# GpSimd takes the last decay level of keys and queries in a chunked gated linear attention with two expert layers

## The chip, the cores and the metric

The kernel runs on one core of a Trainium2 chip: TensorE (matmuls, weight loads beside them), VectorE, ScalarE, GpSimd, and SyncE, whose queue issues the loads. All arithmetic is fp32. The metric is the device time of one execution in microseconds; the median of several executions counts.

## The reference, cut to what matters

```python
def _attn_ref(q, k, v, alpha):                     # 4 x 8 heads, 768 steps, 48 wide
    for t in range(S):
        state = alpha[:, :, t, :, None] * state + np.einsum('bhd,bhe->bhde', k[:, :, t], v[:, :, t])
        y[:, :, t] = np.einsum('bhd,bhde->bhe', q[:, :, t], state)

x = attn_out.transpose(0, 2, 1, 3).reshape(B * S, H * D)   # 3072 x 384
x = _moe_ref(x, ...)        # soft mixture: 8 experts, 32 slots, 384 -> 1024 -> 384, relu
return _moe2_ref(x, ...)    # 384 -> 2048 -> 384, elu
```

The change lies in the attention alone.

## The kernel before

Two heads form a pair: their 48 rows lie at partitions 0 and 64, the 768 steps along the free dimension. There are 16 pairs, and 12 chunks of 64 steps in each. Within a chunk the decay between two steps is built by halving: at level L (blocks of 1, 2, 4, 8, 16, 32 steps) the keys of every first block are multiplied by the product of the decays of the block behind it, and the queries of every second block by that of the block before it. After each level TensorE makes a round of score products (round0 to round5, 48 weight loads and 48 matmuls each: fp32 goes in two passes), and VectorE picks from PSUM, under a mask, the scores that this level completes (copy_predicated). The last level, 32 steps, leaves the keys scaled to the end of their chunk and the queries from its start: from these come the chunks' states and the part of the output that crosses chunks.

The block products of the decays, T of levels 1 to 6, each from the one before, are made by GpSimd (totals_of, L1202; the products are all recorded at L1233); the first of them reads al, the loaded decays. The buffers K, Q and T exist twice, by the pair's parity; al, kr and qr once.

The order of each engine is written by hand, as a body per turn j. In it pair L = j is late (levels 4 to 6), E = j + 1 early (levels 1 to 3), N = j + 2 begins. TensorE's body (L471): round4(L), round1(E) (two rounds), inter(j - 1), round5(L), round2(E), keys_back(L) (six 128 x 128 transposes of the keys, L421), round3(E), outer_products(L), round0(N), intra(L). VectorE's body (L1009): pick3(L), level4(L), first_keys(E), diagonal(E), the scan of j - 1, pick4(L), level5(L), pick1(E) twice, level2(E), level6(L), level3(E), pick2(E), first_queries(N). A level is two products, keys and then queries; all products of VectorE are recorded at L870, picks at L890, score matmuls at L358. Bodies -1 to 1 are written out, 2 to 13 run as a loop of two bodies (an even and an odd one), 14 and 15 are written out again.

The edges around the change: level6 (L991) waits for round5 of its pair, since that round reads the keys which it overwrites. keys_back (L414) waits for its keys; inter (L455) for its queries, which go to a buffer of their own, qf, whose other half ScalarE copies (L709). level3 waits for round2 of its pair, round3 for the level 3 queries. ScalarE's copy of the last scores (L722) also starts when round 5 is done. GpSimd's totals_of(n) waits for al of pair n and, before each level of T, for the keys and queries of pair n - 2 that read the same buffer.

```python
def level6(i, par):                                           # VectorE
    dve.wait_ge(totals, TOTALS * i + 5)
    dve.wait_ge(k_late, 3 * i + 2)
    dve.wait_ge(r_late, 2 * i + 2)                            # round5 of the pair
    block_scale(K[par], K[par], T[par][4], 32, 0).then_inc(k_late, 1)
    dve.wait_ge(q_late, 3 * i + 2)
    later(dve, y_mm, i)
    block_scale(qf, Q[par], T[par][4], 32, 1).then_inc(q_late, 1)
```

Of the kernel before, what the change touches and what calls it, by code (L numbers as in the profile page):

```python
# [24 lines left out]
ALU = mybir.AluOpType  # L25
# [48 lines left out]
def build(nc, q, k, v, alpha, phi, w1, w2, w_in, w_out, masks, ident, stacked, out):  # L74
    with ExitStack() as ctx:
# [133 lines left out]

        totals = sem("totals")  # L210
        k_odd, k_early, k_late = sem("k_odd"), sem("k_early"), sem("k_late")
        q_early, q_late, qf_even = sem("q_early"), sem("q_late"), sem("qf_even")
        r_early, r_late = sem("r_early"), sem("r_late")
        p_early, p_late, p_last = sem("p_early"), sem("p_late"), sem("p_last")
# [45 lines left out]
        @block.sync  # L260
        def _(sp):
            sp.sem_inc(out_st, 16)

            def load_rows(dst, src, i, done):

                for h in range(2):
                    sp.dma_start(dst[h * HB:h * HB + D, :], src[bass.ds(i, 1), h].rearrange("o p s -> (o p) s")).then_inc(done, 16)

            def load_v(i):

                for h in range(2):
# [12 lines left out]
            load_rows(kr, k, 0, k_ld)  # L284
            sp.dma_start(mask_sb[:], masks).then_inc(mask_ld, 16)
            sp.dma_start(id_sb[:], ident).then_inc(id_ld, 16)
            load_v(0)
            sp.dma_start(stk_sb[:], stacked).then_inc(consts_ld, 16)
            sp.dma_start(phi_sb[:], phi_d).then_inc(consts_ld, 16)

            def body(j):

                E, N = j + 1, j + 2
                later(sp, totals, TOTALS * E + 1)
                sp.wait_ge(k_early, 3 * E + 1)
                sp.wait_ge(q_early, 4 * E + 1)
                load_rows(al, alpha, N, al_ld)
                sp.wait_ge(k_odd, E + 1)
                sp.wait_ge(r_early, 5 * E + 2)
                load_rows(kr, k, N, k_ld)  # L300
                sp.wait_ge(q_early, 4 * E + 2)
                load_rows(qr, q, N, q_ld)
                load_w1(E)
                if not (isinstance(j, int) and j < 0):
                    sp.wait_ge(intra_mm, j + 1)
                    load_v(E)

            for j in (-1, 0, 1):
                body(j)
            with sp.Fori(0, (NP - 4) // 2) as m:  # L310
                body(2 * m + 2)
                body(2 * m + 3)
            load_w1(NP - 1)
            sp.wait_ge(intra_mm, NP - 1)
            load_v(NP - 1)
            sp.dma_start(w1a[:, NP:N1A, :], w1_d[:, NP:N1A, :]).then_inc(w1a_ld, 16)

            sp.wait_ge(tr_mm, NP)
            sp.wait_ge(q_late, 3 * NP)
            sp.wait_ge(qf_even, NP)  # L320
            sp.dma_start(w2a[:, 24:32, :], w2_d[:, 24:32, :]).then_inc(w2a_ld, 16)
            sp.wait_ge(y_mm, NP)
            sp.dma_start(w1b[:], w1_d[:, N1A:24, :]).then_inc(w1b_ld, 16)
            sp.dma_start(w2c[:, 2:8, :], w2_d[:, 58:64, :]).then_inc(w2c_ld, 16)
            for g in range(2):
                sp.wait_ge(lt_mm, g + 1)
                for n0, n1 in (((0, 6), (6, 12)), ((12, 18), (18, 24)))[g]:
                    sp.dma_start(w2a[:, n0:n1, :], w2_d[:, n0:n1, :]).then_inc(w2a_ld, 16)
            sp.wait_ge(l_mm, 2)
            sp.dma_start(w2c[:, 0:2, :], w2_d[:, 56:58, :]).then_inc(w2c_ld, 16)  # L330
            sp.wait_ge(mix_pe, 2)
            for n in range(0, 24, 8):
                sp.dma_start(w2b[:, n:n + 8, :], w2_d[:, 32 + n:40 + n, :]).then_inc(w2b_ld, 16)
            sp.wait_ge(h1_mm, 4)
            sp.dma_start(wi_sb[:], wi_d).then_inc(wi_ld, 16)
            for x in range(4):
                sp.dma_start(wo_sb[:, 4 * x:4 * x + 4, :], wo_d[:, 4 * x:4 * x + 4, :]).then_inc(wo_ld[x], 16)
            with sp.Fori(0, NBLK) as n:
                sp.wait_ge(acc_act, 2 * n + 2)
                sp.wait_ge(acc_dve, 2 * n + 2)  # L340
                sp.dma_start(out_d[bass.ds(n, 1)].rearrange("o p a d -> (o p) a d"), o_sb[:]).then_inc(out_st, 16)
            sp.wait_ge(out_st, 16 + 16 * NBLK)
# [3 lines left out]
        def _(pe):  # L346
# [50 lines left out]

            def round4(i, par):

                pe.wait_ge(k_late, 3 * i + 1)  # L400
                pe.wait_ge(q_late, 3 * i + 1)
                pe.wait_ge(p_late, 2 * i + 1)
                pe.sem_inc(pe_go, 1)
                score_round(R4_AT, K[par], Q[par], 16, 1, r_late)

            def round5(i, par):

                pe.wait_ge(k_late, 3 * i + 2)
                pe.wait_ge(q_late, 3 * i + 2)
                pe.wait_ge(p_late, 2 * i + 2)  # L410
                pe.sem_inc(pe_go, 1)
                score_round(R5_AT, K[par], Q[par], 32, 1, r_late)

            def keys_back(i, par):  # L414

                if isinstance(i, int) and i == 0:
                    pe.wait_ge(id_ld, 16)
                pe.wait_ge(k_late, 3 * i + 3)
                later(pe, y_ev, 2 * i)
                for cp in range(CC):  # L420
                    mm = pe.transpose(ps[:, KT_BANK + cp // 4, (cp % 4) * P:(cp % 4 + 1) * P], K[par][:, cp * P:(cp + 1) * P], id_sb[:])  # L421
# [33 lines left out]
            def inter(i):  # L455

                pe.wait_ge(intra_mm, i + 1)
                pe.wait_ge(st_done, i + 1)
                pe.wait_ge(q_late, 3 * i + 3)
                pe.wait_ge(qf_even, i + 1)  # L460
                pe.sem_inc(pe_go, 1)
                for cp in range(CC):
# [227 lines left out]
        def _(act):  # L690
# [17 lines left out]

            def even_queries(i, par):  # L709

                act.wait_ge(q_late, 3 * i + 2)
                later(act, y_mm, i)
                src, dst = (t[:].rearrange("p (c two l) -> p c two l", two=2, l=HALF)[:, :, 0, :] for t in (Q[par], qf))
                nc.scalar.copy(dst, src).then_inc(qf_even, 1)
# [147 lines left out]
        def _(dve):  # L862
# [42 lines left out]
            def first_queries(i, par):  # L905
# [3 lines left out]
                dve.wait_ge(q_ld, 32 * i + 32)  # L909
                later(dve, r_late, 2 * i - 2)  # L910
                later(dve, qf_even, i - 1)
                later(dve, q_late, 3 * i - 3)
                mul(split(Q[par], 1)[:, :, 0, 0], split(qr, 1)[:, :, 0, 0], split(al, 1)[:, :, 0, 0]).then_inc(q_early, 1)
                dve.wait_ge(totals, TOTALS * i + 1)
                mul(split(Q[par], 1)[:, :, 1, 0], split(qr, 1)[:, :, 1, 0], T[par][0][:]).then_inc(q_early, 1)
# [67 lines left out]
            def level5(i, par):  # L983

                dve.wait_ge(totals, TOTALS * i + 4)
                dve.wait_ge(k_late, 3 * i + 1)
                block_scale(K[par], K[par], T[par][3], 16, 0).then_inc(k_late, 1)
                dve.wait_ge(q_late, 3 * i + 1)
                block_scale(Q[par], Q[par], T[par][3], 16, 1).then_inc(q_late, 1)

            def level6(i, par):  # L991

                dve.wait_ge(totals, TOTALS * i + 5)
                dve.wait_ge(k_late, 3 * i + 2)
                dve.wait_ge(r_late, 2 * i + 2)
                block_scale(K[par], K[par], T[par][4], 32, 0).then_inc(k_late, 1)
                dve.wait_ge(q_late, 3 * i + 2)
                later(dve, y_mm, i)
                block_scale(qf, Q[par], T[par][4], 32, 1).then_inc(q_late, 1)

            def scan(i):

# [6 lines left out]
            def body(j, par, has_p=True, has_l=True, has_e=True, has_n=True):  # L1009
# [13 lines left out]
                if has_e:  # L1023
                    pick1(E, 1 - par)
                    level2(E, 1 - par)
                if has_l:
                    level6(L, par)
                if has_e:
                    level3(E, 1 - par)
                    pick2(E, 1 - par)  # L1030
# [164 lines left out]
        def _(pool):  # L1195
# [6 lines left out]
            def totals_of(n, par):  # L1202
# [9 lines left out]
                later(pool, q_early, 4 * old + 4)  # L1212
                block_totals(T[par][1], T[par][0])
                pool.wait_ge(totals, TOTALS * n + 2)
                later(pool, k_late, 3 * old + 1)
                later(pool, q_late, 3 * old + 1)
                block_totals(T[par][2], T[par][1])
                pool.wait_ge(totals, TOTALS * n + 3)
                later(pool, k_late, 3 * old + 2)
                later(pool, q_late, 3 * old + 2)  # L1220
                block_totals(T[par][3], T[par][2])
                pool.wait_ge(totals, TOTALS * n + 4)
                later(pool, k_late, 3 * old + 3)
                later(pool, q_late, 3 * old + 3)
                block_totals(T[par][4], T[par][3])
                pool.wait_ge(totals, TOTALS * n + 5)
                later(pool, decay_done, old + 1)
# [2 lines left out]
            def block_totals(dst, src):  # L1230

                two = src[:].rearrange("p (b two) -> p b two", two=2)
                nc.gpsimd.tensor_tensor(dst[:], two[:, :, 0], two[:, :, 1], ALU.mult).then_inc(totals, 1)  # L1233

            totals_of(1, 1)
            totals_of(2, 0)
            totals_of(3, 1)
            with pool.Fori(0, (NP - 4) // 2) as m:
                totals_of(2 * m + 4, 0)
                totals_of(2 * m + 5, 1)  # L1240
            pool.wait_ge(mix_dve, 1)
            nc.gpsimd.partition_all_reduce(colmax[:], colmax_p[:], P, RMAX).then_inc(mix_pool, 1)

# [30 lines left out]
```

## Time and profile before

| what | value |
|---|---|
| median of 3 runs | 632.86 us (632.4 to 635.16) |
| the profiled execution | 635.28 us, its span 633.4 us |
| busy in the span: TensorE matmuls, weight loads | 548.1 us, 501.9 us |
| VectorE, ScalarE, GpSimd | 409.5 us, 224.3 us, 41.6 us |
| mean granted TensorE clock | 0.997 of full speed |
| bodies written out before the loop, loop, bodies behind it | about 0 to 96, 96 to 304, 304 to 335 us |

Times are in microseconds from the start of the span. The busy shares are means over stages with different limits; which wait ends last in the attention bodies is read from the timeline below. "Issue" is time in which an engine waited for nothing that the profile shows; on TensorE it comes at the turn of the loop and at some places within it.

### The profile page before, as it was taken

Reading aid. Unit: us, or ns where it says so; the run is one execution under the profiler, and the core shown is the slowest. Engines: PE = TensorE matmul, PEld = TensorE weight load, DVE = VectorE, ACT = ScalarE, POOL = GpSimd, SP = SyncE. Lnnn points to the kernel's source line nnn. Section 1 sums busy time; section 2 is a strip of 40 time slices with the busy share of each in tenths; the row PEclk is TensorE's granted clock in tenths of the full one; section 3 lists DMA queues with packets and bytes.
Section 4 is the critical chain, followed back from the end, with each engine's and each line's share of the span. In section 5 each row is a group of like instructions: output and inputs, shape, how many; then the busy total and the mean of one; then the engine's idle time right before and its main releaser. Section 6 shows DMA issues by size and latency. Waiting matters only on the chain.

```text
span 633.4 us, 22765 instructions
## 1 busy us (share of the span) xinstructions
PE 548.1 (87%) x9380; PEld 501.9 (79%) x9380; DVE 409.5 (65%) x703; ACT 224.3 (35%) x413; POOL 41.6 (7%) x98
## 2 busy tenths in 40 slices
PE   2699896878968969769989798799999999999997
PEld 2698885867868858769877333699999999999996
DVE  5766665656635755656653542897877777787873
ACT  1122331232313311322244221664545454454542
POOL 2101111011110110111000000000000000000000
PEclk9999999999999999999999999899999999999999
DMA  5423344233422442334216999100101010010101
GB/s 131 133 60 79 99 109 111 62 75 90 112 46 68 112 111 45 84 99 97 69 31 235 385 373 395 66 1 2 51 1 50 0 50 0 0 50 0 51 1 51
DMA packets 50060, 56.72 MB, mean 90 GB/s; under 512 B 28336, under 2 KB 41904, under 8 KB 49584
## 3 DMA queue, kind: packets, MB, share of 16 engines
q1 hardware_dynamic: 49968, 55.29, 29.5%
q8 instruction: 82, 1.34, 0.9%
q14 instruction: 10, 0.08, 0.1%
HBM read 50.56 MB, written 4.72 MB: 87 GB/s over the span
## 4 chain that ended last, share of the span: by engine, by line
PE 71%; issue 18%; DVE 6%; DMA 3%; ACT 0%; SPq 0%; DVEq 0%; POOLq 0%; POOL 0%; ACTq 0%
PE ps L358 20%; PE ps L654 11%; PE ps L655 11%; PE ps L656 11%; PE ps L451 5%; PE ps L637 3%; DMA wo_sb<-in_moe_w_out 3%; PE ps L433 3%; PE ps L421 2%; PE ps L467 2%; DVE sc L890 2%; PE ps L578 2%; DVE Q L870 1%; DVE K L870 1%; DMA kr<-in_k 1%
## 5 line engine op out<-in xcount | busy, mean ns | idle before, releaser
L358 PE MATMUL ps<-Q,K 48*64 48x32 f32 x3840 | 126.1, 291 | 43.9 <-issue 32.0
L358 PEld LDWEIGHTS ps<-Q,K 48*64 48x64 f32 x3840 | 117.8, 220 | 52.5 <-issue 52.5
L890 DVE COPY_PREDICATED sc<-mask_sb,ps 128x384 f32<-128x384 int32 x96 | 75.8, 790 | 106.5 <-PE ps L451 52.4
L654 PE MATMUL ps<-whi,ghi 128*128 128x384 f32 x384 | 129.9, 338 | 2.2 <-DVE glo L1170 2.2
L655 PE MATMUL ps<-wlo,ghi 128*128 128x384 f32 x384 | 129.6, 337 | 0.0
L656 PE MATMUL ps<-whi,glo 128*128 128x384 f32 x384 | 128.9, 336 | 0.0
L827 ACT ACTIVATE e_sb<-ps 128x512 f32<-128x512 f32 x96 | 57.5, 600 | 90.1 <-PE ps L637 90.1
L707 ACT COPY x_sb<-ps 64x576 f32 (+1 forms) x32 | 20.3, 633 | 164.6 <-PE ps L467 164.2
L655 PEld LDWEIGHTS ps<-wlo,ghi 128*128 128x128 f32 x384 | 72.6, 189 | 3.6
L654 PEld LDWEIGHTS ps<-whi,ghi 128*128 128x128 f32 x384 | 72.6, 189 | 3.6 <-issue 3.4
L656 PEld LDWEIGHTS ps<-whi,glo 128*128 128x128 f32 x384 | 72.5, 189 | 0.0
L1158 DVE SCALAR_TENSOR_TENSOR g_sb<-ps,e_sb 128x512 f32<-128x512 f32 x96 | 66.4, 692 | 3.3
L1170 DVE TENSOR_TENSOR glo<-g_sb,ghi 128x512 fp32r<-128x512 f32 x96 | 65.5, 683 | 0.1
L1153 DVE TENSOR_SCALAR e_sb<-e_sb 128x512 f32<-128x512 f32 x96 | 41.0, 427 | 35.5 <-ACT e_sb L827 34.0
L870 DVE TENSOR_TENSOR K<-K,T 128x384 f32<-128x384 f32 x80 | 49.8, 622 | 19.0 <-PE ps L358 18.9
L838 ACT CAST ghi<-g_sb 128x512 fp32r<-128x512 f32 x96 | 59.0, 614 | 4.2 <-DVE g_sb L1158 4.2
L451 PE MATMUL ps<-v_sb,sc 64*64 64x48 f32 x768 | 44.7, 300 | 2.0 <-ACT kv_sb L735 1.4
L451 PEld LDWEIGHTS ps<-v_sb,sc 64*64 64x64 f32 x768 | 42.8, 218 | 3.0 <-issue 2.7
L358 PE MATMUL ps<-qr,kr 48*64 48x32 f32 x768 | 30.0, 291 | 9.7 <-DMA kr<-in_k 8.1
L637 PE MATMUL ps<-cT,G 128*128 (+1 forms) x96 | 37.5, 392 | 0.4 <-DVE G L1145 0.4
L870 DVE TENSOR_TENSOR Q<-Q,T 128x384 f32<-128x384 f32 x64 | 37.8, 591 | 0.0
L358 PEld LDWEIGHTS ps<-qr,kr 48*64 48x64 f32 x768 | 27.2, 216 | 10.5 <-issue 10.3
(114 smaller groups left out, 557.1 us busy)
## 6 DMA issues: line engine op xcount, KB each, us to landing
w1a<-in_moe_w SPq DMA_DIRECT2D x16, 512.0 KB, 4.9
al<-in_alpha SPq DMA_DIRECT2D x32, 144.0 KB, 2.9
qr<-in_q SPq DMA_DIRECT2D x32, 144.0 KB, 3.3
kr<-in_k SPq DMA_DIRECT2D x32, 144.0 KB, 3.0
v_sb<-in_v SPq DMA_DIRECT2D x64, 72.0 KB, 2.8
w2a<-in_moe_w SPq DMA_DIRECT2D x4, 1152.0 KB, 13.9
w2b<-in_moe_w SPq DMA_DIRECT2D x3, 1536.0 KB, 16.5
out_y<-o_sb SPq DMA_DIRECT2D x6, 768.0 KB, 3.5
```

Source lines behind the costliest of these rows:

```text
L358: mm = pe.matmul(ps[p * C:p * C + C, bank + h, slot * RW + cp * HALF:slot * RW + cp * HALF + HALF], keys[h * HB:h * HB + D, c * C:c * C + ...
L451: mm = pe.matmul(y_at(h, p, cp), sc[par][p * C:p * C + C, h, cp, :], v_sb[p * C:p * C + C, cp, h * D:h * D + D], start=(cp == 0), stop=(cp ...
L637: pe.matmul(ps[:, 4 + f % 4, :], G[:, f * P:(f + 1) * P], cT[:, bass.ds(n * TB, TB)], start=True, stop=True).then_inc(h_mm, 1)
L654: pe.matmul(ps[:, a, 0:DM], g_h, whi[:, f, :], start=(f == 0), stop=False)
L655: pe.matmul(ps[:, a, 0:DM], g_h, wlo[:, f, :], start=False, stop=False)
L656: mm = pe.matmul(ps[:, a, 0:DM], g_l, whi[:, f, :], start=False, stop=(f == FT - 1))
L827: nc.scalar.activation(e_sb[:, f % 2, :], ps[:, 4 + f % 4, :], ACT.Exp).then_inc(e_done, 1)
L838: nc.scalar.copy(ghi[:, f % 4, :], g_sb[:, f % 2, :]).then_inc(ghi_done, 1)
L870: return nc.vector.tensor_tensor(out_, a, b, ALU.mult)
L890: nc.vector.copy_predicated(dst, m, data).then_inc(done, 1)
L1158: nc.vector.scalar_tensor_tensor(out=g_sb[:, f % 2, :], in0=ps[:, 4 + f % 4, :], scalar=0.0, in1=e1_sb[:, f % 2, :], op0=ALU.max, op1=ALU. ...
L1170: nc.vector.tensor_tensor(glo[:, f % 4, :], g_sb[:, f % 2, :], ghi[:, f % 4, :].bitcast(F32), ALU.subtract).then_inc(glo_done, 1)
```

## The change

level6 leaves VectorE's body. GpSimd gets last_level(i), with the same two products: the first blocks' keys in place, and the second blocks' queries into qf, each with a broadcast factor per block. The products count on two new semaphores, k_final and q_final, and k_late and q_late now count two steps per pair instead of three; the waits are rewritten to match. In GpSimd's order last_level(j) stands before totals_of(j + 2), that is, two products ahead of the six of each pair.

```diff
         totals = sem("totals")
         k_odd, k_early, k_late = sem("k_odd"), sem("k_early"), sem("k_late")
+        k_final, q_final = sem("k_final"), sem("q_final")
...
             sp.wait_ge(tr_mm, NP)
-            sp.wait_ge(q_late, 3 * NP)
+            sp.wait_ge(q_final, NP)
             sp.wait_ge(qf_even, NP)
             sp.dma_start(w2a[:, 24:32, :], w2_d[:, 24:32, :]).then_inc(w2a_ld, 16)
...
-                pe.wait_ge(k_late, 3 * i + 3)
+                pe.wait_ge(k_final, i + 1)
...
-                pe.wait_ge(q_late, 3 * i + 3)
+                pe.wait_ge(q_final, i + 1)
...
-            def level6(i, par):
-
-                dve.wait_ge(totals, TOTALS * i + 5)
-                dve.wait_ge(k_late, 3 * i + 2)
-                dve.wait_ge(r_late, 2 * i + 2)
-                block_scale(K[par], K[par], T[par][4], 32, 0).then_inc(k_late, 1)
-                dve.wait_ge(q_late, 3 * i + 2)
-                later(dve, y_mm, i)
-                block_scale(qf, Q[par], T[par][4], 32, 1).then_inc(q_late, 1)
...
                     level2(E, 1 - par)
-                if has_l:
-                    level6(L, par)
                 if has_e:
                     level3(E, 1 - par)
...
                 pool.wait_ge(totals, TOTALS * n + 4)
-                later(pool, k_late, 3 * old + 3)
-                later(pool, q_late, 3 * old + 3)
+                later(pool, k_final, old + 1)
+                later(pool, q_final, old + 1)
                 block_totals(T[par][4], T[par][3])
...
+            def last_level(i, par):
+
+                def odd_even(buf):
+
+                    return buf[:].rearrange("p (c two l) -> p c two l", two=2, l=HALF)
+
+                t = T[par][4][:].rearrange("p (c two) -> p c two", two=2)
+                pool.wait_ge(k_late, 2 * i + 2)
+                pool.wait_ge(r_late, 2 * i + 2)
+                nc.gpsimd.tensor_tensor(odd_even(K[par])[:, :, 0, :], odd_even(K[par])[:, :, 0, :],
+                                        t[:, :, 1].unsqueeze(2).to_broadcast([P, NC, HALF]), ALU.mult).then_inc(k_final, 1)
+                pool.wait_ge(q_late, 2 * i + 2)
+                later(pool, y_mm, i)
+                nc.gpsimd.tensor_tensor(odd_even(qf)[:, :, 1, :], odd_even(Q[par])[:, :, 1, :],
+                                        t[:, :, 0].unsqueeze(2).to_broadcast([P, NC, HALF]), ALU.mult).then_inc(q_final, 1)
+
             totals_of(1, 1)
+            last_level(0, 0)
             totals_of(2, 0)
+            last_level(1, 1)
             totals_of(3, 1)
             with pool.Fori(0, (NP - 4) // 2) as m:
+                last_level(2 * m + 2, 0)
                 totals_of(2 * m + 4, 0)
+                last_level(2 * m + 3, 1)
                 totals_of(2 * m + 5, 1)
+            last_level(NP - 2, 0)
+            last_level(NP - 1, 1)
```

## Rows read from the trace of the kernel before

**Rows 1.** The page: the span, and the shares of the chain that ended last.

```profile
span 633.4 us, 22765 instructions
...
PE 71%; issue 18%; DVE 6%; DMA 3%; ACT 0%; SPq 0%; DVEq 0%; POOLq 0%; POOL 0%; ACTq 0%
```

**Rows 2.** GpSimd by shape: count | busy us, mean ns | idle us before <-releasers.

```profile
L1233 POOL TENSOR_TENSOR T<-al 128x384 f32<-128x384 f32 x15 | 13.1, 873 | 189.3 <-DMA al<-in_alpha 150.2 <-DVE Q L870 39.1
L1233 POOL TENSOR_TENSOR T<-T 128x192 f32<-128x192 f32 x15 | 8.3, 551 | 3.1 <-POOL T L1233 2.9
```

**Rows 3.** Timeline, body 7: start us, us, engine, tiles, count [idle before].

```profile
169.57 0.83 POOL L1233 TENSOR_TENSOR T<-al 128x384 f32<-128x384 f32 x1 [12.90 <-DVE Q L870]
169.86 0.95 DVE L870 TENSOR_TENSOR K<-K,T 128x384 f32<-128x384 f32 x1 [0.47 <-PE ps L358]
...
170.74 0.86 DVE L870 TENSOR_TENSOR qf<-Q,T 128x384 f32<-128x384 f32 x1
171.00 0.93 PEld L421 LDWEIGHTS ps<-id_sb,K 128*128 128x128 f32 x5
...
171.40 1.44 POOL L1233 TENSOR_TENSOR T<-T 128x96 f32<-128x96 f32 x3 [0.22 <-POOL T L1233]
171.52 0.70 DVE L870 TENSOR_TENSOR K<-K,T 128x384 f32<-128x384 f32 x1
172.14 0.62 DVE L870 TENSOR_TENSOR Q<-Q,T 128x384 f32<-128x384 f32 x1
...
172.68 0.56 DVE L890 COPY_PREDICATED sc<-mask_sb,ps 128x384 f32<-128x384 int32 x1
172.97 1.40 PEld L358 LDWEIGHTS ps<-Q,K 48*64 48x64 f32 x48 [0.33 <-issue]
```

**Rows 4.** Timeline, body 8 (columns as in the group before).

```profile
187.86 0.83 POOL L1233 TENSOR_TENSOR T<-al 128x384 f32<-128x384 f32 x1 [13.15 <-DMA al<-in_alpha]
...
193.77 0.56 DVE L870 TENSOR_TENSOR K<-K,T 128x384 f32<-128x384 f32 x1 [0.61 <-PE ps L358]
...
196.09 0.56 DVE L870 TENSOR_TENSOR K<-K,T 128x384 f32<-128x384 f32 x1 [1.29 <-PE ps L358]
...
197.44 1.37 PEld L358 LDWEIGHTS ps<-Q,K 48*64 48x64 f32 x48 [0.33 <-issue]
```

**Rows 5.** Timeline, body 9: GpSimd and VectorE side by side.

```profile
212.59 1.12 POOL L1233 TENSOR_TENSOR T<-al 128x384 f32<-128x384 f32 x1 [13.46 <-DVE Q L870]
...
212.94 1.18 DVE L870 TENSOR_TENSOR qf<-Q,T 128x384 f32<-128x384 f32 x1
...
213.94 0.55 POOL L1233 TENSOR_TENSOR T<-T 128x192 f32<-128x192 f32 x1 [0.23 <-POOL T L1233]
...
214.10 0.80 DVE L870 TENSOR_TENSOR K<-K,T 128x384 f32<-128x384 f32 x1
```

**Rows 6.** Timeline, body 0.

```profile
29.13 0.96 ACT L722 COPY sc<-ps 32x384 f32<-32x384 f32 x2 [2.26 <-PE ps L358]
29.64 0.58 DVE L870 TENSOR_TENSOR K<-K,T 128x384 f32<-128x384 f32 x1
...
30.78 1.50 PE L358 MATMUL ps<-Q,K 48*64 48x32 f32 x48 [1.71 <-DVE Q L870]
```

**Rows 7.** Timeline, bodies 1, 2 and 3.

```profile
47.63 0.54 DVE L870 TENSOR_TENSOR Q<-Q,T 128x384 f32<-128x384 f32 x1
...
51.21 1.40 PEld L358 LDWEIGHTS ps<-Q,K 48*64 48x64 f32 x48 [0.36 <-issue]
...
69.65 1.50 PE L358 MATMUL ps<-Q,K 48*64 48x32 f32 x48 [0.83 <-DVE Q L870]
...
87.59 1.51 PE L358 MATMUL ps<-Q,K 48*64 48x32 f32 x48 [0.38 <-DVE Q L870]
```

**Rows 8.** Timeline, body 15.

```profile
331.59 0.56 DVE L870 TENSOR_TENSOR K<-K,T 128x384 f32<-128x384 f32 x1 [1.76 <-PE ps L358]
...
332.20 1.14 PEld L421 LDWEIGHTS ps<-id_sb,K 128*128 128x128 f32 x6 [0.90 <-DVE K L870]
```

More of the change, by code:

```diff
@@ L398, in round4 @@
             def round4(i, par):
-                pe.wait_ge(k_late, 3 * i + 1)
-                pe.wait_ge(q_late, 3 * i + 1)
+                pe.wait_ge(k_late, 2 * i + 1)
+                pe.wait_ge(q_late, 2 * i + 1)
                 pe.wait_ge(p_late, 2 * i + 1)
@@ L406, in round5 @@
             def round5(i, par):
-                pe.wait_ge(k_late, 3 * i + 2)
-                pe.wait_ge(q_late, 3 * i + 2)
+                pe.wait_ge(k_late, 2 * i + 2)
+                pe.wait_ge(q_late, 2 * i + 2)
                 pe.wait_ge(p_late, 2 * i + 2)
@@ L709, in even_queries @@
             def even_queries(i, par):
-                act.wait_ge(q_late, 3 * i + 2)
+                act.wait_ge(q_late, 2 * i + 2)
                 later(act, y_mm, i)
@@ L911, in first_queries @@
                 later(dve, qf_even, i - 1)
-                later(dve, q_late, 3 * i - 3)
+                later(dve, q_final, i - 1)
                 mul(split(Q[par], 1)[:, :, 0, 0], split(qr, 1)[:, :, 0, 0], split(al, 1)[:, :, 0, 0]).then_inc(q_early, 1)
@@ L985, in level5 @@
                 dve.wait_ge(totals, TOTALS * i + 4)
-                dve.wait_ge(k_late, 3 * i + 1)
+                dve.wait_ge(k_late, 2 * i + 1)
                 block_scale(K[par], K[par], T[par][3], 16, 0).then_inc(k_late, 1)
-                dve.wait_ge(q_late, 3 * i + 1)
+                dve.wait_ge(q_late, 2 * i + 1)
                 block_scale(Q[par], Q[par], T[par][3], 16, 1).then_inc(q_late, 1)
-            def level6(i, par):
-                dve.wait_ge(totals, TOTALS * i + 5)
-                dve.wait_ge(k_late, 3 * i + 2)
-                dve.wait_ge(r_late, 2 * i + 2)
-                block_scale(K[par], K[par], T[par][4], 32, 0).then_inc(k_late, 1)
-                dve.wait_ge(q_late, 3 * i + 2)
-                later(dve, y_mm, i)
-                block_scale(qf, Q[par], T[par][4], 32, 1).then_inc(q_late, 1)
             def scan(i):
@@ L1214, in totals_of @@
                 pool.wait_ge(totals, TOTALS * n + 2)
-                later(pool, k_late, 3 * old + 1)
-                later(pool, q_late, 3 * old + 1)
+                later(pool, k_late, 2 * old + 1)
+                later(pool, q_late, 2 * old + 1)
                 block_totals(T[par][2], T[par][1])
                 pool.wait_ge(totals, TOTALS * n + 3)
-                later(pool, k_late, 3 * old + 2)
-                later(pool, q_late, 3 * old + 2)
+                later(pool, k_late, 2 * old + 2)
+                later(pool, q_late, 2 * old + 2)
                 block_totals(T[par][3], T[par][2])
                 pool.wait_ge(totals, TOTALS * n + 4)
-                later(pool, k_late, 3 * old + 3)
-                later(pool, q_late, 3 * old + 3)
+                later(pool, k_final, old + 1)
+                later(pool, q_final, old + 1)
                 block_totals(T[par][4], T[par][3])
```

## The prediction

> **What bounds the kernel now.** I read three views, in this order. The page first: the span is 633.4 us in an execution of 635.28 us, so 1.9 us lie around it, and in the chain that ended last TensorE holds 71%, waits for nothing visible 18%, VectorE only 6% and GpSimd nothing [rows 1]. So time is won or lost only where something makes TensorE late.
>
> Then the timeline of one body of the attention loop, which is where the change lies. "Body 7" means the turn in which pair 7 is late (levels 4 to 6) and pair 8 early. TensorE's order there is round 5 of pair 7, round 2 of pair 8, the six transposes of keys_back(7), round 3 of pair 8. Round 5 ends near 169.8; VectorE takes up level6(7) at 169.86, released by TensorE; the transposes' weight loads begin at 171.00; level3(8) comes behind level6 in VectorE's order, at 171.52 (keys) and 172.14 (queries); round 3 begins at 172.97 [rows 3]. So round 3 starts about 0.21 us behind the end of the level 3 queries (172.14 + 0.62 = 172.76). The reader is to see that the transposes did not wait for level6's keys (done at 169.86 + 0.95 = 170.81), and that round 3 is the first thing on TensorE that level6 can delay. Behind round 3 VectorE has slack: it next waits several us for intra.
>
> Last, GpSimd, by shape and then beside VectorE. It is almost idle, but it is not free of VectorE: in body 9 the first block totals, 0.83 us where nothing holds them up [rows 4] and 0.87 in the mean of 15 [rows 2], took 1.12 us beside a VectorE product, and the product of qf beside them took 1.18 instead of 0.55 [rows 5]. The starts and ends fit one reading: each waited until the other was done. The totals ended at 212.59 + 1.12 = 213.71, and qf at 212.94 + 1.18 = 214.12, 0.41 us behind. So a product of VectorE that is held up ends 0.41 us after GpSimd's operation, and GpSimd's starts about 0.15 us before the recorded end of VectorE's. In body 7 the pick at 172.68 took its usual 0.56 us beside GpSimd's totals that ran from 171.40 to 172.84 [rows 3]: the picks are not held up, the products are.
>
> **The change, part by part.** VectorE loses two products per body, 16 bodies. GpSimd gains the same two, of 384 elements per partition each. GpSimd's price D for one: the trace has no product with a broadcast operand on GpSimd. The nearest row is its first totals, also 384 results of two inputs, 0.83 us uncontended [rows 4]; the 192-wide ones took 0.55 [rows 2]. I take 0.83. Below, 0.6 would need the contiguous runs to be read faster than the totals' pairs; above, 1.1 is twice VectorE's own 0.56 [rows 4].
>
> The Trainium skill, GPSIMD Engine Reference, section 3 (Performance versus the Vector engine), speaks against such a move: elementwise work belongs on VectorE, GpSimd being 1.96 times slower there. The rows here have 0.83 against 0.56, a factor of 1.5, so the trace bears only half of that out. By the page's factor D would be about 1.1 (an estimate), and the time that of the third rival below.
>
> What is queued behind GpSimd's new waits: last_level(j) stands ahead of totals_of(j+2), so the totals of the pair after next now wait for round 5 and for both new products. In body 8 they ran at 187.86, long before level6 at 193.77 [rows 4]; in body 7 at 169.57, just before it [rows 3]. Their first user, the second half of first_queries, comes behind level 3 and pick2, so nobody waits for them; the load of the next al waits for them too, but also for first_keys of the next body, which is later. No DMA moves, except that the load of w2a at the end waits for the new semaphore.
>
> What goes wrong is where GpSimd's stream now lies: K 0.83, qf 0.83, first totals 0.83, then a pause of about 0.23 and the 192-wide ones 0.55, back to back from round 5's end. This is exactly where VectorE does level 3 of the next pair.
>
> *Odd bodies of the loop* (5, 7, 9, 11, 13), worked for body 7 [rows 3]. GpSimd's K from 169.9 to 170.73, in time for the transposes at 171.00, with 0.2 us to spare. qf to 171.6. VectorE's level 3 keys may start when round 2 is done, about 171.2; held up by qf they end at 171.6 + 0.41 = 172.0. The totals take their turn at 171.87 and end at 172.7; the level 3 queries end at 173.1, round 3 starts at 173.3 instead of 172.97: +0.35. In the others round 3 already starts later behind round 5; the same working gives between 0.05 and 0.25, so about 0.9 for the five.
>
> *Even bodies of the loop* (4 to 12), worked for body 8 [rows 4]. K from 193.8, qf to 195.5, totals to 196.4. The level 3 keys were done from 196.09, alone; now they end at 196.8. The 192-wide totals come between (to 197.2), the queries end at 197.6, round 3 starts at 197.8 instead of 197.44: +0.36. Where round 2 paused longer for code, GpSimd is further on and less is lost; three bodies at 0.36 and two at 0.1 make 1.3.
>
> *The four bodies before the loop.* In body 0 ScalarE's copy shows round 5 done at 29.13; VectorE only reaches level2(1) at 29.64, keys and then queries, and round 2 waits 1.71 for the queries, until 30.78 [rows 6]. GpSimd's K would run from 29.2 to 30.03, so the level 2 keys end at 30.44; qf comes between (to 31.13); the level 2 queries end at 31.54 and round 2 starts 0.1 behind, at 31.64: +0.86. In body 1 the level 2 queries begin at 47.63, some 0.1 us ahead of GpSimd [rows 7], so round 2 keeps its time, K runs to 48.86, qf to 49.73, the totals ahead of the level 3 keys to 50.61, and with the 192-wide ones between, round 3 comes at 52.04 instead of 51.21: +0.83. In body 2 the totals were beside level 3 already and round 3 waited 0.83 for it [rows 7]; nothing changes. In body 3 the two products push the totals by 0.4: +0.41 on the round at 87.59 [rows 7]. Together 2.1.
>
> *The last two.* Body 14 has no totals behind it; qf ends when level 3 may start: 0. In body 15 no round 2 covers the keys: VectorE took them from 331.59 and the transposes came at 332.20 [rows 8], 0.05 behind their end; with 0.83 instead of 0.56 and a slightly later start: +0.35.
>
> What VectorE saves, 2 x 0.55 us per body, is worth nothing by itself: behind level6 it waits for round 2, and further on for round 3 and intra.
>
> Sum: 0.9 + 1.3 + 2.1 + 0.35 = 4.7 us. From the profiled execution's 635.28 this is 640.0; that execution lies 2.4 above the median of the runs, so I put the sum on the median: 632.86 + 4.7 = 637.6. One unknown remains that I cost at nothing: TensorE pauses for code at several places of the loop ("issue" in the chain). If a pause behind round 3 took up the delay, up to 1.5 of it would go. If instead the shifted code of VectorE or GpSimd hit a pause of its own, it would cost a little.
>
> **The rivals.**
>
> *Small (0.22).* GpSimd and VectorE interleave kindly: VectorE's level 3 queries follow its keys without GpSimd coming between, or the pauses for code take the delay up. Then the even and odd bodies lose next to nothing, body 0 and the last keep their 1.2 and a little is lost elsewhere: +1 to +1.5, 634.1. For it: order of turns is seen in few rows. Against it: in body 9 the 0.55 us totals did come between qf and the next product, which began at 214.10 and ended at 214.90, 0.41 behind them [rows 5].
>
> *Not slower (0.10).* The mechanism would be that level 3 gets clear of level6 and GpSimd's products cost VectorE nothing, since they run while VectorE waits for round 2. It decides if D is 0.6 or less: then in the odd bodies qf ends as round 2 ends, and level 3 starts 0.2 to 0.4 earlier than now. The prize is what round 3 waits now beyond the transposes: 0.83 and 0.38 in bodies 2 and 3 [rows 7] and some 0.6 in the loop, 1.8 in all, less the end's 0.2: 632.86 - 1.6 = 631.3. Against it: the totals right behind qf, and the bodies before the loop.
>
> *GpSimd dearer (0.15).* With D at 1.1, twice VectorE's 0.56 [rows 4], the K product just misses the transposes of body 7 (171.05 against 171.00 [rows 3]), and K and qf hold level 3 by another 2 x 0.27 us in each of some 13 bodies: 4.7 + 13 x 0.54 + 0.27 for the end = 12.0, 644.9. Against it: the 0.83 us of as many elements.
>
> **How the numbers follow.** Forecast 637.6, chance 0.53, its own range 634.6 to 640.5. About 0.5% (3.2 us) is what a measurement of this kernel can tell from no change, so "slower" begins at 636.0. That takes four fifths of the forecast's 0.53 (0.42) and the dearer GpSimd's 0.15, less a little for runs that scatter by 2 us: 0.55. "Same" is the small case, most of the not-slower case and the rest of the forecast: 0.41. Faster by over 3.2 us needs more than all of round 3's waits: 0.04. The range leaves out the better part of "not slower" below and half of the dearer case above: 632.2 to 643.0.
>
> **What would show it.** In the profile after: two GpSimd products per body of 0.8 to 0.9 us on K and qf, the first starting within 0.2 us of round 5's end and done before the transposes in all but the last body; the level 3 products at 0.7 to 1.2 instead of 0.55 in most bodies, even ones too; round 3 starting 0.2 us behind the level 3 queries nearly everywhere, with the gap ahead of its loads above 0.33; in body 0 round 2 about 0.9 later; level 5 in even bodies back at 0.55, without any gain. The prediction is wrong if the products on GpSimd take under 0.65, if level 3 stays at 0.55 beside them, or if the pauses of TensorE for code shrink by what round 3 is late.

## The result

The change makes the kernel slower, by about as much as forecast: 639.03 us (median of 9, 634.21 to 640.8) against 633.33 (median of 9, 631.51 to 635.16) of the kernel before on the same chips, a ratio of 1.0082 with a 95% interval of 1.0057 to 1.0107, that is, +5.2 us (3.6 to 6.8). The forecast was +4.7, the range 632.2 to 643.0.

The page of the kernel after, span, busy times and the chain that ended last (before: [rows 1]; VectorE was busy 409.5 us, GpSimd 41.6). The line numbers of TensorE and VectorE are one higher than before: L359 for L358, L871 for L870. GpSimd's totals now stand at L1222, and its two new products at L1233 and L1237; in the experiments these lines shift by a few more, so go by the tiles.

```profile
span 637.2 us, 22717 instructions
...
PE 551.1 (86%) x9380; PEld 501.2 (79%) x9380; DVE 392.7 (62%) x671; ACT 224.8 (35%) x413; POOL 71.4 (11%) x130
...
PE 75%; issue 13%; DVE 7%; DMA 1%; SPq 1%; DVEq 0%; ACT 0%; POOL 0%; POOLq 0%
```

The move itself worked: VectorE lost 16.8 us of busy time, GpSimd gained 29.8, and GpSimd has 0% of the chain. Yet VectorE's share of the chain did not fall with its work: 6% before, 7% here. GpSimd by shape (after; count | busy us, mean ns | idle before):

```profile
L1233 POOL TENSOR_TENSOR K<-K,T 128x384 f32<-128x384 f32 x16 | 14.5, 903 | 238.0 <-PE ps L359 238.0
L1222 POOL TENSOR_TENSOR T<-al 128x384 f32<-128x384 f32 x15 | 14.3, 953 | 3.9 <-DMA al<-in_alpha 3.8
L1237 POOL TENSOR_TENSOR qf<-Q,T 128x384 f32<-128x384 f32 x16 | 13.7, 858 | 0.0
```

The means hold some that waited for VectorE; the free ones take 0.84, where the free totals took 0.83 [rows 4]. What TensorE waited for (line <- cause: us in total, times, longest), two lines of before and then three of after:

```profile
PE ps L358 <- DVE Q L870: 11.3, 12, 3.3
PE ps L421 <- issue: 1.7, 4, 0.6
```

```profile
PE ps L359 <- issue: 31.5, 21, 3.1
PE ps L359 <- DVE Q L871: 17.6, 20, 3.3
PE ps L422 <- POOL K L1233: 1.1, 1, 1.1
```

TensorE waits 6.3 us more for VectorE's queries, 20 times instead of 12 (5.3 us more, 18 times, in a second profile of the same kernel, e5 below), and for GpSimd's keys just once, in the last body. So the loss is to be looked for at VectorE's products, which have become fewer but wait for GpSimd. Body 7 of the kernel after (start us, us, engine, tiles [idle before]; before: [rows 3]):

```profile
172.01 0.84 POOL L1233 TENSOR_TENSOR K<-K,T 128x384 f32<-128x384 f32 x1 [13.89 <-PE ps L359]
172.81 0.84 POOL L1237 TENSOR_TENSOR qf<-Q,T 128x384 f32<-128x384 f32 x1
173.06 1.14 PEld L422 LDWEIGHTS ps<-id_sb,K 128*128 128x128 f32 x6
...
173.18 0.88 DVE L871 TENSOR_TENSOR K<-K,T 128x384 f32<-128x384 f32 x1 [1.90 <-PE ps L359]
173.60 1.15 POOL L1222 TENSOR_TENSOR T<-al 128x384 f32<-128x384 f32 x1
173.99 1.18 DVE L871 TENSOR_TENSOR Q<-Q,T 128x384 f32<-128x384 f32 x1
...
175.38 0.81 PEld L359 LDWEIGHTS ps<-Q,K 48*64 48x64 f32 x25 [1.18 <-issue]
```

GpSimd's keys are done at 172.85, 0.21 ahead of the transposes. Then turns are taken: the level 3 keys end 0.41 behind qf (174.06 against 173.65), the totals come between, the level 3 queries end at 175.17, 0.42 behind the totals, and round 3 starts 0.21 behind them. From the transposes to round 3 it is 2.32 us (173.06 to 175.38); before it was 1.97 (171.00 to 172.97 [rows 3]).

In body 8 (after; before: [rows 4]) the keys go unheld, at 0.56, and the second totals come between them and the queries, which take 0.86. In body 0 (before: [rows 6]) it is level 2 that is held:

```profile
196.26 0.84 POOL L1233 TENSOR_TENSOR K<-K,T 128x384 f32<-128x384 f32 x1 [18.82 <-PE ps L359]
197.06 0.84 POOL L1237 TENSOR_TENSOR qf<-Q,T 128x384 f32<-128x384 f32 x1
197.85 0.83 POOL L1222 TENSOR_TENSOR T<-al 128x384 f32<-128x384 f32 x1
...
198.85 0.56 DVE L871 TENSOR_TENSOR K<-K,T 128x384 f32<-128x384 f32 x1 [3.12 <-PE ps L359]
198.92 0.86 POOL L1222 TENSOR_TENSOR T<-T 128x192 f32<-128x192 f32 x1 [0.24 <-POOL T L1222]
199.32 0.86 DVE L871 TENSOR_TENSOR Q<-Q,T 128x384 f32<-128x384 f32 x1
```

```profile
29.60 0.84 POOL L1233 TENSOR_TENSOR K<-K,T 128x384 f32<-128x384 f32 x1 [14.14 <-PE ps L359]
30.00 0.85 DVE L871 TENSOR_TENSOR K<-K,T 128x384 f32<-128x384 f32 x1
30.40 1.15 POOL L1237 TENSOR_TENSOR qf<-Q,T 128x384 f32<-128x384 f32 x1
30.78 1.19 DVE L871 TENSOR_TENSOR Q<-Q,T 128x384 f32<-128x384 f32 x1
...
32.07 1.19 PE L359 MATMUL ps<-Q,K 48*64 48x32 f32 x36 [2.64 <-DVE Q L871]
```

The last body is the only one where GpSimd's keys are late for the transposes (before: [rows 8]):

```profile
333.97 0.84 POOL L1233 TENSOR_TENSOR K<-K,T 128x384 f32<-128x384 f32 x1 [12.65 <-PE ps L359]
...
334.86 1.14 PEld L422 LDWEIGHTS ps<-id_sb,K 128*128 128x128 f32 x6 [1.19 <-POOL K L1233]
```

### The profile page after: what moved, and what is told of

It reads as the page before. It is cut to its first block, busy times and chain, and to the rows that moved or that the text cites. A ratio compares the mean times of both kernels' runs of the same rounds, so it can differ in the third digit from the quotient of the medians.

```text
span 637.2 us, 22717 instructions
## 1 busy us (share of the span) xinstructions
PE 551.1 (86%) x9380; PEld 501.2 (79%) x9380; DVE 392.7 (62%) x671; ACT 224.8 (35%) x413; POOL 71.4 (11%) x130
## 4 chain that ended last, share of the span: by engine, by line
PE 75%; issue 13%; DVE 7%; DMA 1%; SPq 1%; DVEq 0%; ACT 0%; POOL 0%; POOLq 0%
PE ps L359 21%; PE ps L655 11%; PE ps L656 11%; PE ps L657 10%; PE ps L452 6%; PE ps L638 3%; PE ps L434 3%; DVE sc L891 3%; DVE Q L871 2%; PE ps L468 2%; PE ps L579 2%; PE ps L600 2%; PE ps L422 1%; PE ps L563 1%; DVE K L871 1%
## 5 line engine op out<-in xcount | busy, mean ns | idle before, releaser
L359 PE MATMUL ps<-Q,K 48*64 48x32 f32 x3840 | 127.0, 291 | 48.0 <-issue 30.1
L359 PEld LDWEIGHTS ps<-Q,K 48*64 48x64 f32 x3840 | 119.1, 220 | 56.9 <-issue 56.7
L871 DVE TENSOR_TENSOR K<-K,T 128x384 f32<-128x384 f32 x64 | 39.4, 615 | 32.9 <-PE ps L359 31.2
L871 DVE TENSOR_TENSOR Q<-Q,T 128x384 f32<-128x384 f32 x64 | 41.2, 644 | 0.0
L1233 POOL TENSOR_TENSOR K<-K,T 128x384 f32<-128x384 f32 x16 | 14.5, 903 | 238.0 <-PE ps L359 238.0
L359 PE MATMUL ps<-qr,kr 48*64 48x32 f32 x768 | 29.3, 291 | 10.0 <-DMA kr<-in_k 8.5
```

Of the source, the lines that this page charges most:

```text
L359: mm = pe.matmul(ps[p * C:p * C + C, bank + h, slot * RW + cp * HALF:slot * RW + cp * HALF + HALF], keys[h * HB:h * HB + D, c * C:c * C + ...
L871: return nc.vector.tensor_tensor(out_, a, b, ALU.mult)
```

## The experiments

The theory: the price is the turns that GpSimd's products take with VectorE's level 2 and level 3 products, so it depends on when GpSimd's products and totals run. Rival A: it is the longer way of the keys and queries over GpSimd (0.84 us for 0.56, other semaphores). Rival B: it is the moved code, that is, TensorE's pauses for code in other places. Every edit moves code, so no run holds these pauses still. Ratios are to the kernel before on the same chip; its medians were 635.33 us for e1 to e4 and 635.61 us for e5 to e8.

**e1: the totals wait for the level 3 queries.** GpSimd still does both products, at the same time; only the totals are kept out of level 3.

```diff
                 pool.wait_ge(al_ld, 32 * n + 32)
+                if not (isinstance(n, int) and n == 1):
+                    pool.wait_ge(q_early, 4 * n)
```

> GpSimd keeps both products of the last level in the same places; only the block totals behind them now wait until the level 3 queries of the early pair are done (one more wait per pair). Theory (GpSimd's products and the totals that they push hold VectorE's level 2 and level 3 products by the turn they take with it): the totals are what holds level 3 most, so the gap ahead of round 3's loads falls to 0.33 us nearly everywhere; body 0 keeps its +0.9, the end its +0.3, the waits of before in bodies 2, 3, 5, 9 (1.9 us) go: -0.7 us against the kernel before, ratio 0.999. Rival A (the price is the longer way of the keys over GpSimd, its later start and its semaphores): nothing of that is changed, ratio 1.008. Rival B (the price is moved code, with other pauses of TensorE for code): 1.008 too.

Measured 1.0019 (0.9996 to 1.0041), 635.77 us. Most of the loss is gone with both products still on GpSimd, where A and B were to leave 1.008: neither is the main cause. The 0.999 that was expected lies just below the interval, so the gain was put too high. Body 7 of e1:

```profile
172.47 0.88 DVE L871 TENSOR_TENSOR K<-K,T 128x384 f32<-128x384 f32 x1 [1.76 <-PE ps L359]
173.27 0.55 DVE L871 TENSOR_TENSOR Q<-Q,T 128x384 f32<-128x384 f32 x1
...
174.06 0.83 POOL L1224 TENSOR_TENSOR T<-al 128x384 f32<-128x384 f32 x1 [1.13 <-DVE Q L871]
...
174.36 1.40 PEld L359 LDWEIGHTS ps<-Q,K 48*64 48x64 f32 x48 [0.89 <-issue]
```

The keys are still held by qf (0.88). The queries take 0.55 again and end at 173.82, but round 3 comes only at 174.36: 0.54 behind them, not 0.2. No row names what it waited for; I take it for one of TensorE's pauses for code, which in the kernel before lay inside the transposes (the L421 line above).

**e2: GpSimd writes, but reads nothing large.** Each product is replaced by a product of 4 elements, a fill of 240 elements per partition elsewhere and a fill of its own output, about as long together. The keys and queries of the last level are thus left out.

```diff
-                nc.gpsimd.tensor_tensor(odd_even(K[par])[:, :, 0, :], ..., ALU.mult).then_inc(k_final, 1)
+                nc.gpsimd.tensor_tensor(warm[:, 8:12], warm[:, 0:4], warm[:, 0:4], ALU.mult)
+                nc.gpsimd.memset(xT[:, 0, 0, 0:240], 0.5)
+                nc.gpsimd.memset(odd_even(K[par])[:, :, 0, :], 0.5).then_inc(k_final, 1)
...
(the same for qf)
```

> In place of each of GpSimd's two products of the last level stand a product of 4 elements, a fill of a scratch area and a fill of the product's own output with a constant, together about 0.9 us; places, waits and semaphores are those of the change, so the last scaling of keys and queries is left out. Theory, if it is GpSimd's reading that VectorE's products are held by: the fills hold nothing, so round 2 of body 0 is back (-0.9) and the odd bodies lose nothing; the totals, which are still pushed, go on costing 0.2 to 0.8 us in bodies 1, 3 and the even ones: +2.5 us against the kernel before, ratio 1.004, and level 3's keys at 0.55 us beside the fills. Rival A (way of the keys, semaphores): the same times as the change, 1.008. If writing alone holds VectorE as well: level 3 held beside the fills, 1.008.

Measured 1.0023 (1.0000 to 1.0045), 637.07 us: the path over GpSimd and its semaphores are there, most of the loss is not. Body 7 of e2:

```profile
173.52 0.43 POOL L1240 MEMSET qf<- 128x384 f32 x1
173.58 0.56 DVE L871 TENSOR_TENSOR K<-K,T 128x384 f32<-128x384 f32 x1 [2.03 <-PE ps L359]
173.91 0.92 POOL L1222 TENSOR_TENSOR T<-al 128x384 f32<-128x384 f32 x1
174.05 1.18 DVE L871 TENSOR_TENSOR Q<-Q,T 128x384 f32<-128x384 f32 x1
```

VectorE's keys take 0.56 beside the fill; the queries beside the totals, which read, take 1.18. The Trainium skill, SBUF — State Buffer, section "Who interferes with whom", says that a VectorE instruction with two SBUF inputs contends with a GpSimd instruction that reads SBUF and not with one that only writes it; these four lines agree with both halves. The same section of the Trainium skill calls the shared ports an exclusive lock. Here the held queries end 0.40 us behind the totals (175.23 against 174.83), less than the 0.55 that they take alone, so not all of their time lies behind the lock.

**e3: only the keys move.** VectorE keeps qf in level6's place.

```diff
+            def last_queries(i, par):                  # VectorE, behind level2(E)
+                dve.wait_ge(totals, TOTALS * i + 5)
+                dve.wait_ge(q_late, 2 * i + 2)
+                later(dve, y_mm, i)
+                block_scale(qf, Q[par], T[par][4], 32, 1).then_inc(q_final, 1)
...
(GpSimd's product of qf removed)
```

> Only the keys' product of the last level goes to GpSimd; qf is made by VectorE at its old place. Theory: GpSimd's stream is one product (0.84 us) shorter, the totals are pushed half as far: body 0 still pays 0.9 (the totals come right behind the keys), odd and even bodies about 0.2 each, the end 0.3: +3 us, ratio 1.005. Rival A (way of the keys): the whole price stays, 1.008. Rival B (moved code): anything between 1.000 and 1.008.

Measured 1.0027 (1.0008 to 1.0045), 636.94 us: half of the products, about a third of the loss, though the keys go the way that A blames. That is less than the 1.005 that was expected. Body 0 of e3 shows that the totals step into qf's place:

```profile
29.64 1.14 POOL L1231 TENSOR_TENSOR T<-al 128x384 f32<-128x384 f32 x1
30.02 1.18 DVE L871 TENSOR_TENSOR Q<-Q,T 128x384 f32<-128x384 f32 x1
```

**e4: the products on one chunk of twelve.** The other eleven chunks' last level is left out; qf's half is filled once.

```diff
-                nc.gpsimd.tensor_tensor(odd_even(K[par])[:, :, 0, :], odd_even(K[par])[:, :, 0, :],
-                                        t[:, :, 1].unsqueeze(2).to_broadcast([P, NC, HALF]), ...
+                nc.gpsimd.tensor_tensor(odd_even(K[par])[:, 0:1, 0, :], odd_even(K[par])[:, 0:1, 0, :],
+                                        t[:, 0:1, 1].unsqueeze(2).to_broadcast([P, 1, HALF]), ...
...
(the same for qf)
```

> As the change, but GpSimd's two products cover one chunk of twelve (32 of 384 elements), about 0.25 us each; the last scaling of the other eleven chunks is left out. Theory: the totals start 0.5 us behind round 5's end instead of 1.75, VectorE has lost level 6, so round 3 waits nowhere beyond 0.33 us (-1.9) and only body 0 pays, for totals beside level 2 (+0.6): -1 us, ratio 0.9985; this is the most that taking level 6 out of VectorE's order can bring. Rival A: the way of the keys is shorter by 0.6 us but the semaphores stay; 1.003 to 1.006. Rival B: 1.008.

Measured 0.9997 (0.9978 to 1.0017), 635.54 us. With all waits and TensorE's code in place and products of 0.24 us the loss is gone: B does not hold as the main cause, nor does A in so far as it is semaphores. (e2 and e4 leave out work and so compute other values; that the time does not depend on the values is not tested.) One thing expected was wrong: round 3 still waits beyond 0.33, in bodies 2 and 3 and in the odd bodies of the loop (0.74 to 1.03). Body 7 of e4:

```profile
176.19 1.03 PEld L359 LDWEIGHTS ps<-Q,K 48*64 48x64 f32 x33 [1.03 <-issue]
```

The level 3 queries ran from 174.63 to 175.49 and were done 0.70 earlier: this looks like the pause that e1 showed, at the border of transposes and round 3.

**e5: the change once more**, unaltered, beside e6 to e8.

> The change itself once more, beside the others on one chip, so that its ratio and the experiments' stand on the same runs. Theory and rival A: ratio 1.006 to 1.010, round 3's gap at 0.5 to 1.2 us in the same bodies as in the first profile. Rival B (pauses for code that fall out otherwise in each execution): the same gaps ahead of round 3, but pauses elsewhere that differ from the first profile by a microsecond or more in sum.

Measured 1.0079 (1.0050 to 1.0108), 640.97 us. The odd bodies of the loop take the same 2.32 us from the transposes to round 3 as in the first profile. What rival B expected of pauses elsewhere was seen too: this execution reached its last transposes at 338.49, 3.6 us later than that of the first profile, though it lost 0.8 less at the places of the table below. The ratio is the same all the same.

**e6: both kept out.** e1, and GpSimd's keys also wait for the level 2 queries of the early pair.

```diff
                 pool.wait_ge(r_late, 2 * i + 2)
+                if not (isinstance(i, int) and i == NP - 1):
+                    pool.wait_ge(q_early, 4 * i + 7)
```

> The change with two waits more on GpSimd: the keys' product waits also for the level 2 queries of the early pair, the totals for its level 3 queries. Nothing is moved back to VectorE. Theory: round 2 of body 0 is back at its time of before (-0.9 us against the first experiment), level 3 is held by qf alone; of the price only the end's 0.3 us is left: ratio 0.998 to 1.000 against the kernel before. Rival A (the keys' way over GpSimd): 1.008, as none of that way is shorter.

Measured 0.9963 (0.9945 to 0.9981), 634.24 us: faster than both kernels, with both products on GpSimd. Better than the 0.998 to 1.000 expected; why is not shown. Body 0 of e6: level 2 unheld, round 2 back in its place, GpSimd behind it.

```profile
30.22 0.54 DVE L871 TENSOR_TENSOR Q<-Q,T 128x384 f32<-128x384 f32 x1
30.86 1.50 PE L359 MATMUL ps<-Q,K 48*64 48x32 f32 x48 [1.70 <-DVE Q L871]
30.93 0.84 POOL L1237 TENSOR_TENSOR K<-K,T 128x384 f32<-128x384 f32 x1 [15.57 <-DVE Q L871]
```

**e7: qf alone, behind level 3.** VectorE keeps the keys; GpSimd makes qf when the level 3 queries are done, ahead of the totals.

```diff
+            def last_keys(i, par):                     # VectorE, behind level2(E)
+                dve.wait_ge(totals, TOTALS * i + 5)
+                dve.wait_ge(k_late, 2 * i + 2)
+                dve.wait_ge(r_late, 2 * i + 2)
+                block_scale(K[par], K[par], T[par][4], 32, 0).then_inc(k_final, 1)
...
(GpSimd, in place of its product of the keys)
+                pool.wait_ge(totals, TOTALS * i + 5)
+                if not (isinstance(i, int) and i == NP - 1):
+                    pool.wait_ge(q_early, 4 * i + 8)
```

> VectorE keeps the keys' product at its old place (it is done there while VectorE waits for round 2), GpSimd does qf alone, behind the level 3 queries and ahead of the totals. Theory: nothing of GpSimd's is left beside level 2 or level 3, the end's 0.3 us goes too, round 3 follows the transposes after 0.33 us (or a pause for code) in all bodies: -1.5 us, ratio 0.997 to 0.999. Rival: the waits of before ahead of round 3 were covered by pauses for code or given back at the next one, 1.000.

Measured 0.9964 (0.9944 to 0.9984), 632.81 us, as good as e6. Body 8 of e7: level 3 unheld, round 3 without a wait beyond the 0.33 of [rows 4], and qf beside a pick; GpSimd's turns now fall on first_queries (1.07 instead of 0.55), which has time.

```profile
194.38 0.56 DVE L871 TENSOR_TENSOR K<-K,T 128x384 f32<-128x384 f32 x1 [2.09 <-PE ps L359]
194.85 0.55 DVE L871 TENSOR_TENSOR Q<-Q,T 128x384 f32<-128x384 f32 x1
...
195.63 0.84 POOL L1245 TENSOR_TENSOR qf<-Q,T 128x384 f32<-128x384 f32 x1 [20.68 <-DVE Q L871]
195.73 1.37 PEld L359 LDWEIGHTS ps<-Q,K 48*64 48x64 f32 x48 [0.33 <-issue]
...
196.60 1.07 DVE L871 TENSOR_TENSOR Q<-qr,al 128x384 f32<-128x384 f32 x1 [0.72 <-POOL qf L1245]
```

**e8: the kernel before, with e1's wait alone**, the same two lines in totals_of.

> The kernel before with one wait more: GpSimd's totals of the pair after next wait for the level 3 queries of the early pair. Level 6 stays on VectorE. Theory: VectorE's level 6 and level 3 products are at 0.55 us in all bodies, round 3's waits in bodies 2, 3, 5 and 9 shrink to what level 6 itself makes, at most 0.2: -1 to -1.6 us, ratio 0.9975 to 0.9985. Rival (level 6 in VectorE's order is itself the price of before): 1.000, and only the seventh kernel is faster.

Measured 0.9993 (0.9974 to 1.0012), 634.74 us: no difference from before that can be told, but the interval also holds the 0.9975 to 0.9985 that was expected, and it overlaps with those of e6 and e7. The mean of e8 lies 1.2 us above that of e6 and 1.6 above that of e7 on the same chip, each just outside its uncertainty of 1.1 and 1.2. So it is likely, not shown, that the gain of e6 and e7 is more than the totals' wait, and that the shorter way of VectorE, with qf or all of level6 gone from it, has a part in it.

**All runs in one table.** "Local" is worked out from the timeline of one profiled execution each: the time from the loads of the transposes to those of round 3, summed over the 15 bodies that have both (26.32 us before, 29.42 after), plus that from the level 2 keys to round 2 in body 0 (1.14 and 2.07), plus that from ScalarE's last copy to the transposes in the last body (0.71 and 1.00), less the same of before. "Measured" is the ratio less one, times the median of before.

| run | local, us | measured, us |
|---|---|---|
| the change | 3.10 + 0.93 + 0.29 = +4.3 | +5.2 (3.6 to 6.8) |
| e5 the change again | 2.31 + 0.94 + 0.29 = +3.5 | +5.0 (3.2 to 6.9) |
| e1 totals wait | -2.30 + 1.06 + 0.29 = -1.0 | +1.2 (-0.3 to 2.6) |
| e2 no read | 0.63 + 0 + 0.24 = +0.9 | +1.5 (0 to 2.9) |
| e3 keys only | 1.19 + 0.91 + 0.28 = +2.4 | +1.7 (0.5 to 2.9) |
| e4 one chunk | -0.45 + 0.65 - 0.31 = -0.1 | -0.2 (-1.4 to 1.1) |
| e6 both wait | -1.26 + 0 + 0.29 = -1.0 | -2.4 (-3.5 to -1.2) |
| e7 late qf | -2.63 + 0 + 0 = -2.6 | -2.3 (-3.6 to -1.0) |
| e8 before, totals wait | -1.50 + 0 + 0 = -1.5 | -0.4 (-1.7 to 0.8) |

In seven of nine rows the local sum lies in the measured interval; e6 is out by 0.2, e1 by 0.7, and e5, inside its own, is 1.5 short of the middle. In e3, 1.26 of the sum is body 3 alone, where round 3 starts 1.37 behind its queries: a pause, not VectorE. So the three places fit the medians, but not the single executions: against before, these reached their last transposes between 1.6 us earlier (the change) and 3.0 us later (e4) than their local sums say. What is left would be in the pauses for code elsewhere and in the clock of the stage behind (last section); it was not taken apart and stays open.

## Why the prediction was right

**What bounds the kernel, and the mechanism.** Right. TensorE waits for GpSimd's keys only in the last body, for VectorE's queries 6.3 us more, and e1, e2 and e4, which each take a part of GpSimd's reading away from level 3, take most of the loss away. "Slower" had 0.55, which fits 1.0082.

**The price D.** 0.83 was taken, 0.84 measured. The 1.96 that the Trainium skill, GPSIMD Engine Reference, section 3, gives (for N = 2048) is not seen here, at 384 elements per partition: 0.84 against 0.56 is 1.5. So the dearer rival falls.

**Odd bodies of the loop.** 0.9 was predicted, counted from the end of round 5. By that count (from the end of round 5's last matmul, which is modelled, to round 3's loads) bodies 5 to 13 took 3.33, 3.17, 3.34, 3.45 and 3.44 us before and 3.53 or 3.54 each after: +0.94 (+0.93 in e5), body 7 +0.37 and the others +0.08 to +0.20, as forecast. The table counts from the transposes and so has 1.31 for them (10.29 to 11.60; 1.30 in e5). The 0.37 between the two is body 9, whose transposes came 1.58 behind round 5's end before and 1.21 after, while round 3 came 3.34 and 3.53 behind it. Body 9, two lines of before and one of after:

```profile
213.97 1.14 PEld L421 LDWEIGHTS ps<-id_sb,K 128*128 128x128 f32 x6
...
215.73 1.40 PEld L358 LDWEIGHTS ps<-Q,K 48*64 48x64 f32 x48 [0.62 <-issue]
```

```profile
216.79 1.14 PEld L422 LDWEIGHTS ps<-id_sb,K 128*128 128x128 f32 x6
```

The pause at the border has no part in this: in all five bodies, in the change and in e5, round 3 starts 0.21 behind its queries.

**Even bodies.** 1.3 was predicted; 1.15 measured (7.35 to 8.50), 0.55 in e5, again from the transposes. (From round 5's end these bodies scatter, from -0.61 to +0.87 in the two profiles, by pauses ahead of round 2.) In body 8 it was +0.20 for +0.36 (1.47 before, 1.67 after; +0.48 from round 5's end, 0.28 of it ahead of the transposes): GpSimd was through with its three operations at 198.68, 2.42 us behind round 5 and not 2.6, and round 2 ended later, so that the level 3 keys began at 198.85, 2.59 us behind round 5 where it had been 2.32 (193.77 to 196.09 [rows 4]). So the keys went unheld, and only the second totals came between. The prediction had named this (less is lost where round 2 pauses for code) and put it on two bodies of five.

**The four bodies before the loop.** 2.1 was predicted; 0.93 + 0.56 = 1.49 measured (1.41 in e5). Body 0 was right (+0.86 predicted, +0.93 measured) and body 3 nearly (+0.41, +0.30). Body 1 is the mis-sized term: +0.83 predicted, +0.50 measured. Its order was as foreseen:

```profile
48.89 0.54 DVE L871 TENSOR_TENSOR Q<-Q,T 128x384 f32<-128x384 f32 x1
48.95 1.17 POOL L1233 TENSOR_TENSOR K<-K,T 128x384 f32<-128x384 f32 x1 [12.23 <-PE ps L359]
...
50.08 0.83 POOL L1237 TENSOR_TENSOR qf<-Q,T 128x384 f32<-128x384 f32 x1
50.88 0.82 POOL L1222 TENSOR_TENSOR T<-al 128x384 f32<-128x384 f32 x1
...
52.04 0.85 DVE L871 TENSOR_TENSOR Q<-Q,T 128x384 f32<-128x384 f32 x1
```

But GpSimd's products start 0.80 us behind one another (50.08, 50.88) where the working had 0.87, and the level 3 queries were done 4.00 us behind the start of the level 2 queries (48.89 to 52.89), not 4.2; round 3 followed at 52.96. In body 2, where nothing was to change, 0.25 was won.

**The last two.** Body 15 +0.29 for +0.35; body 14 at most 0.08 for 0.

**The sum** was 4.7; the same places show 4.3 in one execution and 3.5 in another, and the comparison 5.2. Odd bodies came out as forecast by their own count, even bodies and body 1 cheaper. So the forecast is right by its mechanism and most of its terms, while 0.9 to 1.5 us of the measured loss, no more than its interval's half width, lie where the prediction had none. That 4.7 comes so near to 5.2 is in part luck: the terms that were too dear stand against that rest, which is unexplained and may be the pauses for code that the prediction put at nothing.

**The rivals.** "Small" would have needed the turns to miss each other, or the pauses to take the delay; both happened, but in few bodies (body 8 in part). "Not slower" named the right prize, what round 3 waits beyond the transposes: e7 collects 2.3 us where the rival had put 1.8. The shorter products of e4 (0.24 us) do not collect it; e6 and e7, which keep GpSimd out of the way, do.

**The signs.** The level 3 products held (0.88 and 1.18 in every odd body of the loop; in bodies 8, 10 and 12 the queries alone, at 0.86), round 3 about 0.2 behind its queries, round 2 of body 0 later by 0.93, the keys in time in all but the last body: all seen. So was the level 5 product of body 8 back at 0.55, without any gain. Of the signs of being wrong, the first two did not come. The third, pauses for code that shrink by what round 3 is late, cannot be judged: TensorE's waits on "issue" in the attention were 3.7 us less in the change's profile than before, and 6.4 more in e5's, the same kernel.

## What to carry to other kernels

An idle GpSimd is not free for VectorE: where both read SBUF with two inputs each, they took turns here. VectorE got rid of two products of 0.55 us per body, but those left beside GpSimd's took 0.88 and 1.18 instead of 0.55 (body 7), and it was these that TensorE waited for. Before moving work, look at which VectorE instructions lie beside its new place, and at what it pushes behind itself in its queue (here the totals, pushed into level 3); two waits that place it beside picks or behind the product that the bound engine waits for turned +5.0 us into -2.4 here (e5 and e6). The Trainium skill, Perfetto Trace Analysis, section "Optimizing Scalar/DVE Operations", warns that moving work between these two might not help because of their shared port; the change bears it out, and e6 and e7 show an order in which it helps.

## What the runs showed of the hardware that was not expected

**Pauses for code move.** TensorE's waits on "issue" in the attention add up to 42.7 us before, 39.0 in the change and 49.1 in e5, so they differ by 10 us between two executions of one kernel. They also move: four lie inside the transposes before and none there in the change, while e1 and e4 have one at the border to round 3. The profile's instruction transfers, 16 KB each, bear out that they are for code: between 100 and 300 us before, each of the twelve idle stretches of TensorE of 0.5 to 2 us ends 1.1 to 1.8 us behind the landing of one. The stretches at the border in body 7 of e1 and e4 end 1.7 and 1.9 behind one. In the change ten of fourteen such stretches end 1.2 to 1.9 behind one; the other four, 2.2 to 2.6 behind, are those ahead of round 3 in bodies 5, 7, 9 and 11, which wait for VectorE's queries. So a gap marked "issue" ahead of a round may be either, and only what ended just before it tells which.

**The clock's records, and where they count.** Stretches at half clock do not lie at the same place in all profiled executions. From 124 us to the end of the attention the granted clock of e5 is the lower level (0.50 of full speed, 1.2 of 2.4 GHz), in the change it is the upper one, and the score matmuls from 200 to 300 us take 292 and 291 ns. Windows of the change and then of e5 (stretch: us, PE busy, PEclk, DMA share, GB/s):

```profile
180.00:300.00 120.00, 94.13 (x2644) 1.00 0.33 82
```

```profile
180.00:300.00 120.00, 91.01 (x2556) 0.50 0.31 76
```

In the expert layer it counts: the 128x384 matmuls of L563 took 764 ns in the change, where the clock was 0.64 from 361 to 375 us, and 490 in e5 at 1.00. So the stretch from the last transposes to the first matmul of the last layer was 72.3 us before, 75.0 in the change and 72.5 in e5, and the rest 228.9, 227.3 and 228.9 (there the clock was 0.57 from 404 to 408 us before, and 0.86 from 408 to 420 in e5). A difference of 3.8 us between two spans is therefore no measure of the change by itself: here 2.7 of it lie ahead of the last transposes (332.20 [rows 8] and 334.86), and the two other stretches give +2.7 and -1.6.
